# A fused attention and two-layer expert kernel: last tiles by halves of their columns, less filler, and a newly ordered list of steps

**Profile.** One profiled execution on the slowest core, in us unless ns is written; L12 is line 12 of the kernel. 1 busy time (PEld: TensorE's weight loads), 2 busy tenths in 40 slices (PEclk: granted clock), 3 DMA queues, 4 the chain that ended last, 5 costly groups with the idle time before them and its releaser, 6 DMA issues.

```text
span 1881.1 us, 28855 instructions
## 1 busy us (share of the span) xinstructions
PE 1865.2 (99%) x10553; PEld 1670.8 (89%) x10553; DVE 1062.9 (57%) x1766; ACT 779.9 (41%) x1424; POOL 1213.5 (65%) x1234
## 2 busy tenths in 40 slices
PE   9999999999999999999999999999999999999999
PEld 8888888888898998888888888899888888888898
DVE  7647855555556665555555555666555555555655
ACT  5544343333345444333333333554433333333442
POOL 5746576666666967666666666786666666666583
PEclk9999999999999999999999999999999999999999
DMA  8431222222222222222222222323122222222210
GB/s 269 158 101 50 76 86 72 68 68 68 68 68 90 68 86 82 66 67 71 64 73 66 70 68 65 101 68 102 56 68 68 68 68 68 68 68 68 79 46 34
DMA packets 111163, 146.58 MB, mean 78 GB/s; under 512 B 5552, under 2 KB 74672, under 8 KB 110768
## 3 DMA queue, kind: packets, MB, share of 16 engines
q1 hardware_dynamic: 111024, 144.74, 24.6%
HBM read 136.86 MB, written 7.86 MB: 77 GB/s over the span
## 4 chain that ended last, share of the span: by engine, by line
PE 95%; DVE 3%; issue 1%; POOL 1%; ACT 0%; DVEq 0%; ACTq 0%; POOLq 0%
PE banks L1122 16%; PE banks L1123 15%; PE banks L1124 15%; PE banks L1146 15%; PE banks L1145 15%; PE banks L1144 15%; PE banks L1049 1%; PE banks L1030 1%; PE banks L1064 1%; PE banks L1036 0%; PE banks L1160 0%; PE banks L1073 0%; DVE t_sum L848 0%; DVE m_sb L912 0%; DVE xc L855 0%
## 5 line engine op out<-in xcount | busy, mean ns | idle before, releaser
L941 DVE SCALAR_TENSOR_TENSOR acc<-banks,prob,acc 128x512 f32<-128x512 f32 x507 | 380.6, 751 | 508.1 <-PE banks L1146 507.7
L1122 PE MATMUL banks<-xc,w1c 128*128 128x384 f32 x1594 | 537.0, 337 | 2.6 <-DVE xc L855 1.0
L1123 PE MATMUL banks<-xc,w1c 128*128 128x384 f32 x1594 | 536.6, 337 | 0.0
L1124 PE MATMUL banks<-xc,w1c 128*128 128x384 f32 x1594 | 534.1, 335 | 0.0
L648 POOL TENSOR_TENSOR w1c<-w_sum,w1c 128x512 fp32r<-128x512 f32 x246 | 315.0, 1302 | 296.9 <-ACT w1c L707 296.8
L1146 PE MATMUL banks<-w2c,h_sb 128*128 128x512 f32 x1260 | 499.6, 396 | 0.0
L1144 PE MATMUL banks<-w2c,h_sb 128*128 128x512 f32 x1260 | 494.4, 392 | 3.5 <-DVE h_sb L917 1.6
L1145 PE MATMUL banks<-w2c,h_sb 128*128 128x512 f32 x1260 | 497.0, 394 | 0.0
L654 POOL TENSOR_TENSOR w2c<-raw,w2c 128x512 fp32r<-128x512 f32 x210 | 268.0, 1298 | 272.4 <-ACT w2c L713 272.4
L757 ACT ACTIVATE h_sb<-banks 128x384 fp32r<-128x384 f32 x384 | 188.2, 491 | 612.8 <-DVE banks L873 212.4
L1122 PEld LDWEIGHTS banks<-xc,w1c 128*128 128x128 f32 x1594 | 299.3, 188 | 38.1 <-DVE banks L879 3.5
(11 more groups left out here) (102 smaller groups left out, 1661.5 us busy)
## 6 DMA issues: line engine op xcount, KB each, us to landing
raw<-in_moe_w SPq DMA_DIRECT2D x219, 512.0 KB, 4.2
q_t<-in_q SPq DMA_DIRECT2D x18, 256.0 KB, 5.3
k_t<-in_k SPq DMA_DIRECT2D x18, 256.0 KB, 5.3
rows_v<-in_v SPq DMA_DIRECT2D x18, 256.0 KB, 4.7
raw<-in_moe_w_out SPq DMA_DIRECT2D x9, 512.0 KB, 4.8
out<-acc SPq DMA_DIRECT2D x18, 256.0 KB, 4.6
x_dram<-x_ring SPq DMA_DIRECT2D x12, 256.0 KB, 4.1
xr<-x_dram SPq DMA_DIRECT2D x2, 1536.0 KB, 7.3
```

What stands on the lines that cost most here:

```text
L941: ins = nc.vector.scalar_tensor_tensor(row, y, prob[:, m, e:e + 1], row, ALU.mult, ALU.add)
L1122: nc.tensor.matmul(dst, w_hi, xs[:, kt, HI, :], start=opens and kt == 0, stop=False, skip_group_check=True)
L1123: nc.tensor.matmul(dst, w_hi, xs[:, kt, LO, :], start=False, stop=False, skip_group_check=True)
L1124: last = nc.tensor.matmul(dst, w_lo, xs[:, kt, HI, :], start=False, stop=kt == 1, skip_group_check=True)
```

**Old kernel.**

| | before |
|---|---|
| median of the runs | 1882.58 us |
| the profiled execution | 1882.9 us |
| its span in the profile | 1881.1 us |
| TensorE (PE) busy | 1865.2 us, 99% |
| VectorE (DVE) busy | 1062.9 us, 57% |
| GpSimd (POOL) busy | 1213.5 us, 65% |
| ScalarE (ACT) busy | 779.9 us, 41% |
| share of the chain that ended last | PE 95%, DVE 3%, POOL 1%, issue 1% |
| granted TensorE clock | 1.00 in every stretch read |
| down matmul, 512 columns, spacing in the chain | 0.23 us |
| up matmul, 384 columns, spacing in the chain | 0.18 us |

**Task.**

```python
scores = scale * np.matmul(q_c, k_c.transpose(0, 1, 2, 4, 3))
attn = np.exp(scores - np.max(scores, axis=-1, keepdims=True))
attn = attn / (np.sum(attn, axis=-1, keepdims=True) + 1e-09)
x = np.matmul(attn, v_c)                     # laid out as 2304 x 512

P = np.exp(x @ w_gate - (x @ w_gate).max())  # 2304 x 8
for _ in range(8):
    P /= P.sum(1, keepdims=True) + 1e-09
    P /= P.sum(0, keepdims=True) + 1e-09
    P *= N / E
for e in range(E):                           # F = 1024
    out += P[:, e:e + 1] * (np.maximum(x @ w1[e], 0.0) @ w2[e])

h = np.maximum(np.maximum(out @ m_w1, out @ m_w2), out @ m_w3)   # 768 wide
result = h @ m_wout
```

**Change tried.** It does the following:

- The fillers before the first scores (13 and 5), before the second (2) and further on (36 in all) become 7, 0, 0 and 20. One filler is one matmul in the program and two passes in the trace.
- The list `FIRST` now covers ups 4 to 13 in a new order of its own, where before it covered up to 9 and the rest followed the pattern. `SECOND`, the passage, is reordered too, and covers one more up of the second layer.
- The last down of the run and, in each batch, the one joined tile whose sum ends last (tile 5) are split: six matmuls on the first 256 columns into one bank, then six on the other 256 columns into another bank, with a semaphore after each half. VectorE adds each half by itself, the transposes of tile 5 wait for each half by itself, and the stores of the last tile are two. The tile that opens the joined sum is written by halves too, into the same two banks, and is not added.

```diff
@@ -40,7 +40,7 @@
     PIECE = 1024
     GROUP_COLS = 32
     AHEAD = 5
-    WARM = 13
+    WARM = 7
...
         y_done, acc_done, stored = sem("y_done"), sem("acc_done"), sem("stored")
+        half_done, half_added = sem("half_done"), sem("half_added")
 
...
         FIRST = """
-            lq0 lk0 lk1 x5 s0 lq1 e0 lk2 load1.0 x2 s1 n0 e1 lk3 lq2 n1 lq3 lq4 x11 s2 t0 w1a.0 lv0 x2 t1 lk4 lq5 v0 e2 lg0 hA0 s3
-            g0 e3 n2 n3 lv1 lv2 s4 lk5 x1 a0 lk6 v1 lk7 w1s.0 x3 g1 x3 t2 e4 s5 a1 t3 n4 v2 load2.0 e5 n5 lq6 x3 g2 lk8 s6 tT10
-            w2.0 lv3 a2 v3 lk9 x3 g3 lq7 lA0 t4 tT20 lq8 t5 s7 lv4 e6 lq9 hA2 a3 load1.1 v4 lv5 lq10 lv6 n6 x4 g4 hT20 tT11 tT21
-            hT11 load2.1 x1 a4 load1.2 tT30 x2 v5 lT11 tT41 x3 g5 hT41 hA1 t6 tT40 tT12 lq11 h220 lq12 a5 tT32 lq13 tT22 s8 lA1
...
-            load2.5 lo3.22 d2.1 lo3.21 a16 w1s.4 v17 d2.2 g17 a17 m4.1 gmax0 d3.3 m4.5 d3.4 gmax1 w1a.5 w1s.5 m4.2 m4.6 d3.5 m4.3
-            c4.11 c4.12 d3.0 m4.7 w2.4 lo4.11 gmax2 c4.22 lo4.12 d3.1 m4.4 c4.21 gmax3 lo4.22 lo4.21 load1.7 load2.6 gmax4 d3.2
...
-            scale4 m9.6 m9.3 load2.11 d7.2 c9.12 scale5 d8.3 lo9.11 m9.7 c9.22 merge3 lo9.12 d8.4 d8.5 m9.4 lo9.22 d8.0 c9.21 d8.1
-            lo9.21 w2.9 d8.2 merge4
+            lq0 lk0 lk1 s0 lq1 e0 lk2 load1.0 s1 n0 e1 lk3 lq2 n1 lq3 lq4 x7 s2 t0 w1a.0 lv0 x1 t1 lk4 lq5 v0 e2 lg0 hA0 s3
+            g0 e3 n2 n3 lv1 lv2 s4 lk5 a0 lk6 v1 lk7 w1s.0 x2 g1 x2 t2 e4 s5 a1 t3 n4 v2 load2.0 e5 n5 lq6 x2 g2 lk8 s6 tT10 w2.0
+            lv3 a2 v3 lk9 x2 g3 lq7 lA0 t4 tT20 lq8 t5 s7 lv4 e6 lq9 hA2 a3 load1.1 v4 lv5 lq10 lv6 n6 x3 g4 hT20 tT11 tT21 hT11
+            load2.1 a4 load1.2 tT30 x1 v5 lT11 tT41 g5 hT41 hA1 t6 tT40 tT12 lq11 h220 lq12 a5 tT32 lq13 tT22 s8 lA1 hT32 lA2 hT22
...
+            load2.5 lo3.22 d2.1 lo3.21 a16 w1s.4 v17 d2.2 g17 a17 w2.4 w1a.5 m4.1 d3.3 gmax0 m4.5 d3.4 m4.2 d3.5 w1s.5 c4.11 m4.6
+            d3.0 lo4.11 load1.7 m4.3 c4.12 gmax1 gmax2 m4.7 c4.22 lo4.12 d3.1 m4.4 lo4.22 c4.21 lo4.21 d3.2 gmax3 rows0 gmax4 m5.1
...
+            d8.0 lo9.22 d8.1 m9.4 c9.21 w1a.11 d8.2 m10.1 m10.5 lo9.21 w1s.11 d9.3 m10.2 c10.11 m10.6 m10.3 m10.7 lo10.11 d9.4
+            d9.5 w2.10 c10.12 merge5 load1.13 c10.22 d9.0 w1a.12 lo10.12 d9.1 merge0 lo10.22 m10.4 d9.2 m11.1 d10.3 m11.5 m11.2
+            m11.6 c10.21 m11.3 w2.11 c11.11 m11.7 lo10.21 c11.12 lo11.11 c11.22 d10.4 d10.5 d10.0 lo11.12 m11.4 w1s.12 m12.1
...
+            w1s.15 m13.2 d11.1 lo12.21 d11.2 d12.3 c13.11 d12.4 m13.6 m13.3 load1.16 w2.13 d12.5 lo13.11 c13.12 m13.7 d12.0 c13.22
+            d12.1 d12.2 m13.4 lo13.12 lo13.22 c13.21 load2.15 merge1 lo13.21 load1.17 merge2
         """
         SECOND = """
-            w2.1 m0.1 m0.5 d0.0 m0.2 w1a.2 m0.6 c0.11 w1s.2 m0.3 lo0.11 m0.7 c0.12 lo0.12 c0.22 d0.3 d0.1 lo0.22 m0.4 c0.21
-            load1.4 hA0 d0.4 lo0.21 d1.0 d1.3 turn.0 d1.4 h220 tT30 w1a.3 turn.3 l220 d1.1 tT10 turn.4 h221 load1.5 tT31 w1s.3
-            tT20 d0.2 lA0 hA1 tT40 hT0 lA1 turn.1 tT11 d1.2 d0.5 hA2 load1.6 tT21 tT41 lT0 hT1 turn.2 d1.5 lA2 tT12 l221 turn.5
-            hT12 lT1 m1.1 tT22 lT12 tT42 h222 tT32 m1.2 hT22 hT32 m2.1 m1.5 lT22 m1.6 c1.11 l222 m1.3 m1.7 lT32 m2.2 hT42 c1.12
-            lo1.11 w2.2 lT42 c1.22 m1.4 w1a.4 m2.5 c1.21 m2.6 w1s.4 m2.3 lo1.12 c2.11 c2.12 lo1.22 lo1.21 load2.3 m2.7 lo2.11
-            c2.22 m3.1 lo2.12 m2.4 w1a.5 lo2.22 c2.21 lo2.21 xload.0 m3.5 m3.2 c3.11 m3.6 lo3.11 w1s.5 m3.3 c3.12 m3.7 lo3.12
-            c3.22 m4.1 load1.7 lo3.22 mlo3.12 m3.4 c3.21 lo3.21 mlo3.22 mlo3.11 mlo3.21 load2.4
+            m0.1 m0.5 m0.2 m0.6 w1a.2 c0.11 d0.0 lo0.11 d0.3 w2.1 w1s.2 m0.3 c0.12 m0.7 c0.22 lo0.12 d0.1 m0.4 load1.4 c0.21
+            lo0.22 d0.4 lo0.21 d1.0 d1.3 turn.0 d1.4 w1a.3 tT30 w1s.3 turn.3 h220 d1.1 load2.3 d0.2 hA0 tT10 lA0 tT20 h221 tT40
+            hA1 turn.4 l220 xload.0 lA1 turn.1 d1.2 tT11 hT0 tT31 tT21 l221 load1.5 d0.5 hA2 tT41 hT1 turn.2 lA2 d1.5 turn.5 h222
+            lT0 tT12 m1.1 hT12 lT1 tT22 hT22 lT12 tT32 m1.2 lT22 m2.1 hT32 c1.11 l222 load1.6 m1.5 tT42 hT42 m1.6 m1.3 lT32 w1a.4
+            c1.12 m1.7 m2.2 lT42 c1.22 m1.4 load2.4 c1.21 m2.5 m2.6 lo1.11 lo1.12 lo1.22 lo1.21 m2.3 w1s.4 m2.7 c2.11 w2.2 m3.1
+            lo2.11 m2.4 m3.5 m3.2 c2.12 c2.22 lo2.12 w1a.5 c2.21 m3.6 lo2.22 m3.3 lo2.21 c3.11 m3.7 c3.12 lo3.11 lo3.12 w1s.5
+            load1.7 c3.22 m4.1 mlo3.12 lo3.22 m3.4 c3.21 m4.5 m4.2 lo3.21 m4.6 mlo3.22 mlo3.11 c4.11 lo4.11 d2.3 load1.8 w1a.6
+            m4.3 m4.7 c4.12 m5.1 lo4.12 c4.22 m4.4 lo4.22 w1s.6 c4.21 lo4.21 tT1* d2.4 mlo3.21
         """
...
@@ -332,22 +340,17 @@
                 return (kind, first, numbers[1])
             return (kind, first, *(int(x) for x in numbers[1:]))
 
-        FIRST_UPS, SECOND_UPS, NEXT_UPS = 10, 3, 4
-        MERGE_STEPS = range(2 * QUARTS + 1, 2 * QUARTS + 4)
+        FIRST_UPS, SECOND_UPS, NEXT_UPS = 14, 4, 4
         order = [entry(word, 0, 0, 0) for word in FIRST.split()]
         for b in range(NB):
             for s in range(NEXT_UPS if b else FIRST_UPS, UPS_E - 1):
                 u = b * UPS + s
                 step = expert_step(u, [(b * DOWNS + s - 1, t) for t in TILES])
-                if b == 0 and s in MERGE_STEPS:
-                    first = 2 * (s - MERGE_STEPS[0])
-                    at = [i for i, x in enumerate(step) if x[0] == "lo"]
-                    step[at[0] + 1:at[0] + 1] = [("merge", TILES[first])]
-                    at = [i for i, x in enumerate(step) if x[0] == "lo"]
-                    step[at[2] + 1:at[2] + 1] = [("merge", TILES[first + 1])]
                 order += step
-            order += [entry(word, b * UPS + UPS_E - 1, b * DOWNS + UPS_E - 2, 2 * b + (2 if word.startswith("xload") else 1))
-                      for word in SECOND.split() if b < NB - 1 or not word.startswith("xload")]
+            for word in SECOND.split():
+                for_next = word.startswith("xload") or word.endswith("*")
+                if b < NB - 1 or not for_next:
+                    order.append(entry(word, b * UPS + UPS_E - 1, b * DOWNS + UPS_E - 2, 2 * b + (2 if for_next else 1)))
             for j in range(SECOND_UPS, 3 * QUARTS2 - (b < NB - 1)):
                 u, g = b * UPS + UPS_E + j, j // 3
                 n = b * DOWNS + UPS_E + g - 1
@@ -434,8 +437,17 @@
                     d_before[tile] = last_in.get(d_home[tile]) if not own else None
                 last_in[d_home[tile]] = added.get(tile)
 
-        def d_bank(n, t):
-            return banks[:, d_home[n, t], :]
+
+        HALVES = (slice(0, D // 2), slice(D // 2, D))
+        halved = [(b * DOWNS + UPS_E - 1, JOINED[-1]) for b in range(NB)] + [(LAST_N, TILES[-1])]
+        first_half_bank = {x: 6 if x[0] == LAST_N else 7 for x in halved}
+        first_half_bank.update({(n - 1, t): 7 for n, t in halved[:-1]})
+
+        def d_parts(n, t):
+
+            if (n, t) in first_half_bank:
+                return list(zip(HALVES, (first_half_bank[n, t], d_home[n, t])))
+            return [(slice(0, D), d_home[n, t])]
 
         def turned_tile(b, t):
 
@@ -574,8 +586,13 @@
                 sp.dma_start(xr[:, :, :], x_dram[i // 2 - 1]).then_inc(xr_landed, DMA)
 
             def store(b, t):
+                n = (b + 1) * DOWNS - 1
+                if (n, t) in halved:
+                    sp.wait_ge(half_added, halved.index((n, t)) + 1)
+                    sp.dma_start(out_v[b * TPB + t][:, HALVES[0]], tile_row(b, t)[:, HALVES[0]]).then_inc(stored, DMA)
                 sp.wait_ge(acc_done, out_count(b, t))
-                sp.dma_start(out_v[b * TPB + t], tile_row(b, t)).then_inc(stored, DMA)
+                part = HALVES[1] if (n, t) in halved else slice(0, D)
+                sp.dma_start(out_v[b * TPB + t][:, part], tile_row(b, t)[:, part]).then_inc(stored, DMA)
 
             for x in order:
                 if x[0] in ("lq", "lk"):
@@ -595,7 +612,7 @@
                     load_x(x[1])
                 elif x[0] == "d" and (x[1] + 1) % DOWNS == 0:
                     store(x[1] // DOWNS, x[2])
-            sp.wait_ge(stored, NT * DMA)
+            sp.wait_ge(stored, (NT + 1) * DMA)
 
         @block.gpsimd
         def _(pool):
@@ -918,28 +935,34 @@
                     .then_inc(h_ready[c], 1)
 
             def add_tile(n, t):
+                if opens_sum(n, t):
+                    return
+                for part, bank in d_parts(n, t):
+                    first_half = (n, t) in halved and part.start == 0
+                    if first_half:
+                        dve.wait_ge(half_done, halved.index((n, t)) + 1)
+                    else:
+                        dve.wait_ge(y_done, place_of_tile[n, t])
+                    add_columns(n, t, part, banks[:, bank, part]).then_inc(half_added if first_half else acc_done, 1)
+
+            def add_columns(n, t, part, y):
                 b, kind, e, g = down_of(n)
                 m = b * TPB + t
-                if opens_sum(n, t):
-                    return
-                y, row = d_bank(n, t), tile_row(b, t)
```

(90 more changed lines are left out.)

**After the run.** The edit hardly moved the run time (-0.32%).

The changed kernel took 1877.05 us (median of 8 runs, 1875.38 to 1878.15) where the kernel before took 1882.64 us beside it (8 runs, 1880.82 to 1883.13). The ratio is 0.9968, with a 95% interval of 0.9959 to 0.9977: between 4.3 and 7.7 us faster. The profiled execution took 1877.26 us, with a span of 1875.5 us.

The account below looks back on a forecast made before the run. The prediction took TensorE to bound the kernel, busy for 99% of the span. Minus 2 at the start, 1.5 in ups 4 to 13, 1 in the passage and 0.2 at the end: 1882.6 - 4.7, about 1878.0 us, range 1873.5 to 1882.0.

Parts of the forecast that it names:

- What bounds the kernel: Whole span: TensorE busy for 99%, 1865.2 of 1881.1 us, at full clock; only its work or 15.9 us idle can be won.
- Start: Before and around the first scores: 13 fillers dropped bring scores 1 to 2 us earlier, 16 later ones 0.5 to 1; minus 2.
- Ups 4 to 13: Reordered early ups: waits of 1.5 us for second weights and 1.1 us for column sums can go; minus 1.5 us.
- strongest way to the other side: Scores meet data not landed, and reordered ups trade removed waits for new ones; 2 us lost, 1884.5 us.
- Passage: Passages to the second layer: 2.3 us off the waits, 1.2 us added for seven split tiles; net minus 1 us.
- End: End of the run: last add about 0.4 instead of 0.69 us, last store half as large, split costs 0.2; net minus 0.2.

**Why the prediction was right.**

The forecast was 1878.0 us, from four terms that summed to 4.7 us off 1882.6; measured were 1877.05 us and 5.6 us off. The main cause of the outcome is in two parts. The greater is the passage to the second layer, with its new order and its tile in halves: in the first pair of traces, compared by when each starts the same matmul, the three passages gain 0.80, 0.95 and 2.54 us, 4.3 of the 5.6. The other is the filler: with the 29 removed fillers put back and all else as changed, the kernel took 1880.39 us where the changed one took 1876.49 on the same chip, 3.9 us, or 3.1 us among executions with the same mean granted clock. In the first pair of traces only 0.8 us of that show, for two reasons of the clock: the changed kernel's came up at 10.3 us instead of 4.1, which cost 0.9 us, and it fell to half for 3.4 us at 44 us, which cost 1.5, while the other's did not.

**Luck.** On the first chip seven of the changed kernel's eight executions had a mean clock below full. For the kernel before it is on record for one, at full clock, and all eight of its times (up to 1883.13 us) lie below the shortest that this kernel took with a clock below full elsewhere, 1883.24 us. Like for like, on one chip, the change is worth 7.4 us at full clock (1882.92 to 1875.53 us) and 7.7 at a mean of 0.999. So the forecast of 4.7 us was further off than it looks, and comes near to 5.6 because slower clocks hid part of the gain.

1. **What bounds the kernel: right, with a gap.** I said that TensorE bounds it, busy for 99% of the span, and that only work taken off it or its idle time can be won. That held. But I took the clock as full everywhere, from slices of 47 us. In the changed kernel's trace it was at half for 3.4 us from about 44 us on, and the lead over the kernel before fell from 2.23 us at the first product to 0.77 at the next up. And in both kernels it was low at the start, where the clock column reads 1.00 and only the spacing of the filler passes (0.21 us, then 0.11) tells. Busy time counts a slow matmul as busy.

2. **Start: predicted minus 2, measured minus 0.8 in the first pair of traces, minus 3.6 in another (all fillers back against the changed kernel), minus 3.1 in times matched by clock.** I reasoned that the early fillers removed (about 4.1 us) would gain less than their time, because the scores would wait for the landing of q and k. They do: the chain of the changed kernel begins with a transfer landing 4.52 us after issue, and VectorE starts on the second tile's scores 0.87 us earlier than before; where the clock was up by 5.0 us, with all fillers back as the measure, it was 2.4 us. I took the 16 later fillers for idle time in disguise, worth 0.5 to 1 us. With these alone put back the first product's lead shrank from 2.23 to 1.26 us, 1.0 us; but four traces with the same start led by 1.81 to 3.09 us, and at full clock those fillers cost about 2 us in the times. So the mechanism was right and the size too small; that one trace shows less than was forecast is the clock. The 36 filler passes before the first scores show it too: 5.73 us in one trace and 6.38 in another, by whether the clock came up at 4.1 or 5.4 us.

3. **Ups 4 to 13: predicted minus 1.5, measured minus 0.24.** I took two waits off, 1.5 us for the second weights and 1.1 for the column sums, almost whole. The step that failed is to count every removed wait as gained. The wait for the second weights did go. But the wait for a column sum (L1206, then L1238) grew, and one for an addition of VectorE (L958) came (TensorE's waits from 140 to 330 us, kernel before and then changed):

```profile
PE banks L1144 <- POOL w2c L654: 1.5, 1, 1.5
PE banks L1206 <- DVE small L960: 1.1, 2, 0.8
```

```profile
PE banks L1238 <- DVE small L983: 1.4, 1, 1.4
PE banks L1168 <- DVE acc L958: 0.7, 1, 0.7
```

   Waits of 2.6 us became 2.1 us. That waits would be traded for new ones on VectorE's additions was the prediction's strongest way to the other side; it took most of the term, but did not turn the sum. No run undid this list alone, so that the term rests on the traces.

4. **Passage: predicted minus 1, measured minus 4.3; the term that was mis-sized most.** I had taken 2.3 us off the waits for the last addition and the others, and added 1.2 for splitting tiles. Three errors. The list of waits gave the transposes of the three last-added tiles 2.5 us of idle time, and I took that for the price. But the idle time of a pipelined engine is shorter than the stall: between the last matmul of the down and the transposes lay 1.24 us in the kernel before, 1.01 more than the 0.23 of a matmul, for a wait shown as 0.84. Second, I counted "about 1 us" for the other waits of the passages, where the list for the whole span had 2.4 (1.6 for `h_sb`, 0.8 for `m_sb`), and looked at no passage but the first; in the third, waits of 0.8 and 0.7 us between the second layer's products were there to be removed, and 2.54 us were gained. Third, the split tile was dear in the sum (0.2 us each, 1.2 for seven, and the last one counted again in the term for the end) and is nearly free: twelve matmuls at 0.12 us are 1.44 us where six at 0.231 are 1.39, 0.05 us more for a tile. The estimate of 0.13 came from rounding: with the 384-column spacing at 0.173 instead of 0.18, the same step gives 0.115.

   The cause within the passage is shown by two runs. With the old order of the passage and the halves kept, the kernel took 1879.46 us, and from up 1 to the end its trace gains 2.3 us less than the changed kernel. With the new order and no tile split, it gains 1.1 us less there, of it 0.6 at the end; its median of 1876.77 us is not apart from the changed kernel's, though at an equal clock it is 0.6 to 1.2 us slower. The two overlap: in the passages the order alone brings 3.6 us and the halves alone 1.8, and both 4.3.

5. **End: predicted minus 0.2, measured minus 0.5.** The last addition took 0.42 instead of 0.69 us (I had said 0.4), and the last transfer 2.1 instead of 2.4. The mechanism was right; the cost of the split was too high, and I gave the smaller store no number.

So the total was right because errors cancelled: in the first pair of traces 1.3 us too much for the ups, 1.2 us too much for the start, and 3.3 us too little for the passages.

**What makes the clock fall is half open.** My theory after the first traces was that less filler leaves TensorE too idle before 44 us, so that the clock falls. Three runs contradict it: with six, with 16 and with all 29 put back the clock fell in the profiled execution. What all six traces with a fall share is what stands just before it: two idle stretches, 0.87 us and about 1.0, while TensorE waits for ScalarE and VectorE within the first up, and the fall comes within 1.1 us of their end. But the two traces without a fall have the same idle stretches (TensorE busy for 2.12 and 2.13 of 4 us there, against 2.07 to 2.15), so what decides between a fall and none stays open. The kernel before had a mean clock below full in 20 of 27 executions, so the change did not bring the falls. No run put a filler into those two stretches or removed the waits. What the fall costs is measured: 1.46 us between first product and next up in the first pair of traces, and 1.3 to 2.0 us between executions of the same kernel at 1.000 and at 0.999 (0.7 where one of the two groups is a single execution). The Trainium skill, in "TensorE: Matmul & The Clock Gate", section "What's actually happening", says that the array runs at either 1.2 or 2.4 GHz by recent activity, and that the window in which activity is judged "doesn't reset when your kernel starts". The traces agree with the first: a stretch wholly inside a fall reads 0.50, as 44 to 46 us of the kernel with six fillers back, stretches wholly outside read 1.00, and each fall follows idle time. With the second they are compatible, since the same idle stretches have a fall behind them in some executions and not in others; no run here isolates it.

**What to carry to other kernels.**

A wait that one step loses is often a wait that another gains: before counting a removed wait, look at what the engine waits for next, and in every repetition of the stretch, since the last of three can hold other waits than the first. Filler that is to keep an engine's clock up stands in the queue like work: see whether the data it covers has landed, see whether it stands where the engine is idle at all, and measure it by putting it back on the same chip. To see what comes before a fall of the clock, place the stretch by the fall itself: 38 to 44 us showed 5.34 busy us of 6 where the fall came at 46.37, behind an idle stretch that this misses. Compare executions with the same mean granted clock before comparing medians; here that changed the gain from 5.6 to 7.4 us. When runs of one kernel spread by more than the effect, compare starts of the same work in the traces; here the gain from up 1 to the end came out between 4.72 and 4.88 us in five traces with four amounts of filler, while medians moved by microseconds.
